# The second MLP's products as 2x2 blocks in seven products over pairs of token tiles

## The diff under test

The first MLP and the attention stay. The second MLP takes two token tiles at a time (a duo, three in all). Weights and inputs are cut into 2x2 blocks, and each block product is computed from seven products of sums of blocks in place of eight (the Winograd form of Strassen's scheme). The `up` phase of a duo goes over eight folds of 256 hidden features, seven products each; the `down` phase then goes over seven products, eight folds each. Every product is six matmuls. GpSimd makes the weight sums and splits them, 88 of 112 during the first MLP and 24 after it; they are stored to DRAM and streamed back, 256 KB per product, into a ring of twelve slots, once for each duo. VectorE and ScalarE form the input sums, combine the products in PSUM (three roles of banks) and square the result; GpSimd makes the sums of hidden blocks for the `down` phase. The output comes out features first and is turned in blocks of 32x32 by VectorE, and stored in pieces of 32 elements. `w_in_hi` and `w_in_lo` get another order of their axes; sizes and splits of the first MLP are otherwise as before.

```diff
+    ROLE = (0, 2, 1, 0, 1, 2, 1)
+    FOLDS = FC // 2
+    DUOS = TILES // 2
+    DUO = 2 * FOLDS * 7
+    SLOTS = 12
+    A_MADE = ((0, 0, None), (3, 1, None), (6, 3, None), (1, 3, (2, 3, ALU.add)), (4, 2, (0, 2, ALU.subtract)),
+              (2, 0, (3, 0, ALU.subtract)), (5, 1, (1, 0, ALU.subtract)))
+    B_MADE = ((0, 0, None), (1, 0, (1, 0)), (2, 0, (3, 0)), (3, 2, None), (6, 0, (2, 0)), (5, 3, None), (4, 1, (3, 1)))
+    A_POS = {k: n for n, (k, _, _) in enumerate(A_MADE)}
+    def up_product(t, i, k):
+        return DUO * t + 7 * i + k
+    def down_product(t, k, i):
+        return DUO * t + 7 * FOLDS + FOLDS * k + i
+    def step_product(r):
+        t, n = divmod(r, 7 * FOLDS)
+        return DUO * t + 7 * FOLDS + n
+    def up_bank(t, i, k):
+        return (5 + 4 * t + 3 * i + ROLE[k]) % 8
+    def down_bank(t, s, k):
+        return (5 + 4 * t + 2 * ROLE[k] + s) % 8
...
+    MADE_IN, count = {}, 0
+    for n, p in enumerate(p for p in range(6, 47) if p % 8 in range(1, 7)):
+        size = (3, 2, 2)[n % 3] if n < 15 else (4, 3)[(n - 15) % 2]
+        MADE_IN[p] = range(count, count + size)
+        count += size
+    MADE_FIRST, MADE_ALL = count, 2 * FOLDS * 7
+    B_FIRST = {41: (0, 1, 2), 42: (3, 4), 43: (5, 6), 44: (7, 8, 9), 45: (10, 11), 46: (12, 13)}
+    B_BEHIND = {j: v for v, j in enumerate((2, 5, 8, 11, 14, 17, 20, 27, 31, 35, 39, 43, 47, 51))}
...
-    w2_dram = nc.dram_tensor("w2_dram", (FC, P, 2, KC, P), F32, kind="Internal").ap()
+    w2_dram = nc.dram_tensor("w2_dram", (2, FOLDS, 7, P, 2, 2 * P), F32, kind="Internal").ap()
...
+            y_raw = sb("y_raw", [P, 2, 2, NT], F32, second)
+            w_ring = sb("w_ring", [P, SLOTS, 2, 2 * P], F32R, second)
+            g_first = sb("g_first", [P, 4, 4, NT], F32, second)
...
+            def load_ring(m):
+                t, n = divmod(m, DUO)
+                down, n = divmod(n, 7 * FOLDS)
+                i, k = (n % FOLDS, n // FOLDS) if down else divmod(n, 7)
+                if t == 0:
+                    u = 7 * (FOLDS * down + i) + A_POS[k]
+                    sp.wait_ge(w2_stored[u % 4], 16 * (u // 4 + 1))
+                if m < SLOTS:
+                    sp.wait_ge(hidden_ready, STEPS - FC + 4 + m + 1)
+                else:
+                    sp.wait_ge(product_done, m - SLOTS + 1)
+                sp.dma_start(w_ring[:, m % SLOTS].bitcast(F32), w2_dram[down, i, k]).then_inc(ring_loaded[m % SLOTS], 16)
...
+            def store_out(o):
+                t, n = divmod(o, 8)
+                block, half = divmod(n, 2)
+                d, side = ((0, 0), (1, 1), (0, 1), (1, 0))[block]
+                row, col = NT * (2 * t + side), P * (2 * d + half)
+                sp.wait_ge(y_turned, o + 1)
+                for a in range(4):
+                    at = slice(32 * a, 32 * a + 32)
+                    sp.dma_start(out[row:row + NT, col:col + P][:, at].rearrange("(j x) b -> x j b", x=32),
+                                 y_stage[at, 2 + o % 2].rearrange("x (j b) -> x j b", b=32)).then_inc(out_stored[o % 2], 16)
...
+            left = MADE_FIRST
+            for t in range(DUOS):
+                for i in range(FOLDS):
+                    for n in range(7):
+                        load_ring(up_product(t, i, n) + SLOTS)
+                        if i == 0 and n == 5 and t > 0:
+                            store_out(8 * t - 2)
+                            store_out(8 * t - 1)
+                    if t == 0 and i == 0:
+                        store(TILES - 1)
+                    if t == 0 and i >= 1:
+                        for u in range(left, min(left + 4, MADE_ALL)):
+                            store_w2(u)
+                            if u % 7 == 6 and u + 1 < MADE_ALL:
+                                load_w2(u // 7 + 1)
+                        left = min(left + 4, MADE_ALL)
+                for j in range(7 * FOLDS):
+                    if step_product(7 * FOLDS * t + j) + SLOTS < DUOS * DUO:
+                        load_ring(step_product(7 * FOLDS * t + j) + SLOTS)
+                    if t + 1 < DUOS and j == 0:
+                        load_y(t + 1, 0)
+                    if t + 1 < DUOS and j == 18:
+                        load_y(t + 1, 1)
+                    if j in (38, 46, 54):
+                        store_out(8 * t + (j - 38) // 4)
+                        store_out(8 * t + (j - 38) // 4 + 1)
+            store_out(8 * DUOS - 2)
+            store_out(8 * DUOS - 1)
+            for s in out_stored:
+                sp.wait_ge(s, 16 * 4 * 4 * DUOS)
...
+            def make_a(u, tiles):
+                n, m = divmod(u, 7)
+                k, at, summed = A_MADE[m]
+                if m == 0:
+                    pool.wait_ge(w2_loaded, 32 * (n + 1))
+                if summed:
+                    one, two, op = summed
+                    pool.wait_ge(w2_split, u)
+                    pool.tensor_tensor(a_blocks[:, at], a_blocks[:, one], a_blocks[:, two], op).then_inc(w2_summed, 1)
+                    pool.wait_ge(w2_summed, 4 * n + m - 2)
+                if tiles > 0:
+                    pool.wait_ge(y_stored[u % 4], 16 * tiles)
+                if u >= 4:
+                    pool.wait_ge(w2_stored[u % 4], 16 * (u // 4))
+                hi, lo = a_made(u)[:, 0].bitcast(F32R), a_made(u)[:, 1].bitcast(F32R)
+                pool.tensor_scalar(hi, a_blocks[:, at], 1.0, 1.0, ALU.mult, ALU.mult).then_inc(w2_hi_ready, 1)
+                pool.wait_ge(w2_hi_ready, u + 1)
+                pool.tensor_tensor(lo, a_blocks[:, at], hi.bitcast(F32), ALU.subtract).then_inc(w2_split, 1)
...
+            def make_t(t, k, i):
+                one, two, at = {1: (1, 0, 0), 2: (3, 0, 0), 4: (3, 1, 1), 6: (2, 0, 0)}[k]
+                before = 7 * FOLDS * t + i + 1
+                if k == 1:
+                    pool.wait_ge(b12_ready, FOLDS * t + i + 1)
+                    pool.wait_ge(step_ready, before)
+                elif k == 2:
+                    pool.wait_ge(b22_ready, FOLDS * t + i + 1)
+                    pool.wait_ge(step_ready, before + FOLDS)
+                elif k == 4:
+                    pool.wait_ge(t_ready[1], FOLDS * t + i + 1)
+                else:
+                    pool.wait_ge(b21_ready, FOLDS * t + i + 1)
+                    pool.wait_ge(step_ready, before + 2 * FOLDS)
+                pool.tensor_tensor(g_block(i, at), g_block(i, one), g_block(i, two), ALU.subtract).then_inc(t_ready[k], 1)
+            for u in range(MADE_FIRST, MADE_ALL):
+                make_a(u, TILES)
+            for t in range(DUOS):
+                for k in (1, 2, 4, 6):
+                    for i in range(FOLDS):
+                        make_t(t, k, i)
...
+            def product_waits(q, k):
+                if k == 3:
+                    pe.wait_ge(p1_copied, q + 1)
+                elif k == 4:
+                    pe.wait_ge(p16_summed, q + 1)
+                elif k == 5:
+                    pe.wait_ge(p15_summed, q + 1)
+                elif k == 6:
+                    pe.wait_ge(c22_ready, q + 1)
+            def up_fold(t, i):
+                q = 10 * t + i
+                if i == 0:
+                    pe.wait_ge(x2_lo_ready, 14 * (t + 1))
+                    if t > 0:
+                        pe.wait_ge(c12_ready, q)
+                if i == 1 and t == 0:
+                    for s in out_copied:
+                        pe.wait_ge(s, 2 * TILES)
+                elif i == 1:
+                    pe.wait_ge(c11_ready, q - 1)
+                if i == 2 and t == 0:
+                    pe.wait_ge(h_copied, STEPS)
+                if i >= 2:
+                    for s in (c11_ready, c12_ready, c21_ready):
+                        pe.wait_ge(s, q - 1)
+                for k in range(7):
+                    m = up_product(t, i, k)
+                    pe.wait_ge(ring_loaded[m % SLOTS], 16 * (m // SLOTS + 1))
+                    product_waits(q, k)
+                    to = psum[:, up_bank(t, i, k)]
+                    for c in range(2):
+                        hi, lo = (w_ring[:, m % SLOTS, part, P * c:P * c + P] for part in range(2))
+                        pe.matmul(to, hi, x2(k, c, 0), start=(k < 3 and c == 0), stop=False, skip_group_check=(k >= 3))
+                        pe.matmul(to, hi, x2(k, c, 1), start=False, stop=False, skip_group_check=(k >= 3))
+                        last = pe.matmul(to, lo, x2(k, c, 0), start=False, stop=(c == 1), skip_group_check=(k >= 3))
+                    last.then_inc(product_done, 1)
+            def down_fold(t, k, i):
+                q, m, r = 10 * t + FOLDS, down_product(t, k, i), 7 * FOLDS * t + FOLDS * k + i
+                if i == 0 and k != 1 and k < 3:
+                    for s in (c11_ready, c12_ready, c21_ready):
+                        pe.wait_ge(s, q - 2 if k == 0 else q - 1)
+                if i == 0 and k == 1:
+                    pe.wait_ge(c11_ready, q)
+                    pe.wait_ge(c12_ready, q - 1)
```

(186 more changed lines are left out.)

253 lines of the change are left out of this document (149 added, 104 removed).

## What the kernel has to compute

```python
x = attn_out.transpose(0, 2, 1, 3).reshape(B * S, H * D)   # 3072 x 512
h = x @ w_in          # first MLP: 512 -> 2048
x = (h * np.cos(h)) @ w_out
h = np.maximum(x @ w2_in, 0.0)   # second MLP
return h * h @ w2_out            # 3072 x 512
```

## Where the time went without the edit

| | before |
|---|---|
| time, median of 3 runs | 1231.38 us (1231.30 to 1232.52) |
| span of the profiled execution | 1231.2 us |
| TensorE (PE) busy | 1204.2 us, 98%, 6096 matmuls |
| VectorE (DVE) busy | 756.1 us, 61% |
| ScalarE (ACT) busy | 542.0 us, 44% |
| GpSimd (POOL) busy | 624.9 us, 51% |
| chain that ended last | PE 89%, DVE 6%, all else 5% |
| DMA | 118.8 MB, 96 GB/s over the span |

### Its profile

How to read it: one execution, slowest core, us unless ns; L and a number is a source line. 1 busy time by engine, 2 the same in 40 slices (tenths; PEclk the granted TensorE clock), 3 DMA queues, 4 the chain that set the end, 5 groups by cost and what they waited for, 6 DMA issues and landing times.

```text
span 1231.2 us, 18012 instructions
## 1 busy us (share of the span) xinstructions
PE 1204.2 (98%) x6096; PEld 978.7 (79%) x6096; DVE 756.1 (61%) x1512; ACT 542.0 (44%) x1116; POOL 624.9 (51%) x689
## 2 busy tenths in 40 slices
PE   6789999999999999999999999999999999999998
PEld 4667778878887888888888888888888888888887
DVE  5589998889899999888888823223323223223222
ACT  4656666557666666666433322222222222222212
POOL 5468867556766566655544433333333333333332
PEclk9999999999999999999999999999999999999999
DMA  5534434334533444343165431231131221312211
GB/s 131 138 73 107 107 103 139 98 90 108 143 100 94 128 119 105 98 119 93 63 195 154 137 114 52 52 111 52 50 113 52 88 76 52 120 43 52 86 44 60
DMA packets 190116, 118.80 MB, mean 96 GB/s; under 512 B 102848, under 2 KB 154176, under 8 KB 190016
## 3 DMA queue, kind: packets, MB, share of 16 engines
q1 hardware_dynamic: 190016, 117.56, 34.4%
HBM read 96.54 MB, written 20.97 MB: 95 GB/s over the span
## 4 chain that ended last, share of the span: by engine, by line
PE 89%; DVE 6%; ACT 1%; DMA 1%; issue 1%; SPq 1%; POOL 1%; DVEq 0%; ACTq 0%; POOLq 0%
PE psum L576 13%; PE psum L578 13%; PE psum L577 13%; PE psum L600 7%; PE psum L601 7%; PE psum L602 7%; PE psum L595 7%; PE psum L597 6%; PE psum L596 6%; PE psum L671 3%; PE psum L635 3%; PE psum L656 2%; DVE act_a L1025 1%; DVE turns L1023 1%; DMA raw<-in_q_dram 1%
## 5 line engine op out<-in xcount | busy, mean ns | idle before, releaser
L490 POOL TENSOR_SCALAR w_out_hi<-w_out_raw 128x512 fp32r<-128x512 f32 x192 | 135.0, 703 | 525.9 <-PE psum L602 312.7
L576 PE MATMUL psum<-x_parts,w_in_hi 128*128 128x512 f32 x768 | 299.6, 390 | 2.8 <-ACT hs L819 2.8
L578 PE MATMUL psum<-x_parts,w_in_lo 128*128 128x512 f32 x768 | 299.0, 389 | 0.0
L577 PE MATMUL psum<-x_parts,w_in_hi 128*128 128x512 f32 x768 | 298.8, 389 | 0.0
L492 POOL TENSOR_TENSOR w_out_lo<-w_out_raw,w_out_hi 128x512 fp32r<-128x512 f32 x192 | 267.4, 1393 | 16.0
L1041 DVE TENSOR_TENSOR g_lo<-act_a,g_hi 128x512 fp32r<-128x512 f32 x192 | 143.4, 747 | 186.9 <-ACT g_hi L831 181.8
L821 ACT ACTIVATE hs<-psum 128x512 f32<-128x512 f32 x96 | 57.4, 598 | 360.4 <-PE psum L578 360.4
L576 PEld LDWEIGHTS psum<-x_parts,w_in_hi 128*128 128x128 f32 x768 | 144.1, 188 | 34.9 <-issue 5.2
L578 PEld LDWEIGHTS psum<-x_parts,w_in_lo 128*128 128x128 f32 x768 | 144.2, 188 | 30.2
L577 PEld LDWEIGHTS psum<-x_parts,w_in_hi 128*128 128x128 f32 x768 | 144.1, 188 | 29.7
L505 POOL TENSOR_SCALAR probs<-probs,row_inv 128x232 f32<-128x232 f32 (+1 forms) x192 | 140.6, 748 | 42.5 <-DVE row_inv L994 42.5
(11 more groups left out here) (75 smaller groups left out, 1622.1 us busy)
## 6 DMA issues: line engine op xcount, KB each, us to landing
w_out_raw<-in_moe_w_out_dram SPq DMA_DIRECT2D x192, 256.0 KB, 2.7
vals<-in_v_dram SPq DMA_DIRECT2D x80, 112.0 KB
w_stage<-in_moe_w_in_dram SPq DMA_DIRECT2D x32, 256.0 KB, 2.9
w_dram<-w_stage SPq DMA_DIRECT2D x16, 512.0 KB, 3.3
y_dram<-y_stage SPq DMA_DIRECT2D x24, 256.0 KB, 3.8
x_raw<-y_dram SPq DMA_DIRECT2D x6, 1024.0 KB, 5.2
out_dram<-y_stage SPq DMA_DIRECT2D x24, 256.0 KB, 3.4
raw<-in_k_dram SPq DMA_DIRECT2D x144, 32.0 KB, 2.2
```

The lines of the kernel that those rows point to most:

```text
L576: pe.matmul(to, hi, x[:, 0, c], start=(c == 0), stop=False)
L577: pe.matmul(to, hi, x[:, 1, c], start=False, stop=False)
L578: last = pe.matmul(to, lo, x[:, 0, c], start=False, stop=(c == KC - 1))
```

## A guess before measuring

The prediction took TensorE to bound the kernel, busy all of the time in the second MLP. 1231 - 65 + 9 + 10 + 5 + 6 + 2 = 1198, taken as 1195 us since some waits overlap, between 1174 and 1228 us.

## Timing with the edit

Run time went up by 6.5%.

| | before | after |
|---|---|---|
| time, median | 1231.95 us (4 runs, 1231.3 to 1232.96) | 1312.74 us (4 runs, 1308.91 to 1315.81) |
| ratio to before, 95% interval | | 1.0646 (1.0628 to 1.0663) |
| span of the profiled execution | 1231.2 us | 1312.4 us |
| matmuls | 6096 | 5808 |

What follows compares the result with a forecast made beforehand.

Steps and rivals of the forecast that it cites:

- Fewer matmuls, 65 us: Second MLP: 2016 matmuls in place of 2304, all on the path that sets the end, 65 us removed.
- The down phases, 10 us for the output stores: Output blocks turned in two buffers: VectorE waits for stores in 128-byte pieces, 10 us over three pairs of tiles.
- The first MLP, 6 us: First MLP: GpSimd gets 112 weight sums and splits, VectorE the input sums; GpSimd has the room, 6 us added.
- Pauses between phases, 9 us: After each up phase VectorE's last operations delay the first down product, some 3 us, three times: 9 us added.
- Output stores and tail, 10 + 5 us: Waits for output stores, 10 us over three pairs of tiles; last blocks summed, turned and stored after the matmuls, 5 us.
- The weight stream, 2 us: Second MLP: weights stream at 193 GB/s, above the 148 GB/s seen; twelve slots should carry it, 2 us added.
- the strongest rival: Second MLP: stream holds only 148 GB/s, 138 us more, about 1304 us; chance of any slower result 0.10.

Runs made afterwards that it cites:

- the test on the kernel before: Kernel before the change, with extra GpSimd subtractions, then multiplications, in the second MLP whose results nobody uses: 1233.4 us, one run, beside 1232.5 us.

## Review

### Why the prediction was wrong

The forecast was 1195 us, 36 us faster; the kernel became 81 us slower, 1312.7 us. With the 65 us of matmuls that it does save, 146 us of new time have to be accounted for. The main cause is work given to GpSimd, which takes turns with VectorE's operations instead of running beside them, while VectorE feeds TensorE. Two groups of it count. With the 96 sums of hidden blocks in the down phases cut to one column, the kernel took 1266.6 us (46 us less), and VectorE's low parts in the second down phase went from 1.1 us on average to 0.69 us. With the weight sums and splits, most of them in the first MLP, cut to one column, it took 1274.8 us (38 us less); how much of that is VectorE slowed and how much is GpSimd late with its own splits was not told apart. Nor were the two groups cut together.

- **Fewer matmuls, 65 us.** This step, 288 matmuls fewer at 0.227 us each, was right: 5808 matmuls for 6096, and an up phase of 336 matmuls takes 80.8 us with its pause, for 76.2 us without any wait.
- **The down phases, 10 us for the output stores.** This is the step that failed first. The prediction priced VectorE's operations at 0.75 us, and of what VectorE and GpSimd do inside these phases it counted only the waits for the stores: GpSimd's 96 sums of hidden blocks have no term at all. The 0.75 us came from a stretch of the kernel before in which the two engines seldom met: 27 of its 36 low parts took 0.69 us. In each down phase GpSimd makes 32 subtractions of 1.6 to 1.7 us; a low part of VectorE beside one takes 1.77 us, for 0.69 us by itself. A product lasts 1.36 us on TensorE, so VectorE falls behind: TensorE waited 53.9 us for low parts (pauses and late inputs included), and the phases took 108, 107 and 91 us for 76 us of matmuls, 77 us lost. Up to 14 us of the 77 is the clock, an estimate from the 0.94, 0.95 and 0.98 granted in these phases. With GpSimd's sums cut short 28 us of the 77 stay. Made by VectorE itself, the same sums left the kernel at 1273.6 us, with VectorE busy 12 us less in the second down phase although it had 32 operations more.
- **The first MLP, 6 us.** This step failed too: the term was 50 us, seam included. "GpSimd has the room" looked at its busy share (65%) and not at what its work does to VectorE, which stood at 88%; nor at GpSimd's own lateness: TensorE waited for split weights twice, up to 5.3 us. A weight sum with its split also took it about 2.0 us on average, not the 1.6 us estimated. With w_out kept split in DRAM, which takes 80 splits from GpSimd and leaves the weight sums, the change alone came to 1272.0 us. The last 14 us of the 50 stay when the weight sums are cut short; 4.5 us of it is a wait of TensorE for the low parts of the input sums (9.0 us in the kernel after), which the prediction had in its list without a price. The rest was not taken apart.
- **Pauses between phases, 9 us.** Right for the pause itself, VectorE's last operations ahead of each down phase: 2.7 us, three times. Missing were the waits for the inputs of the next pair of tiles, loaded only when the down phase begins: ScalarE stood for 12 us, TensorE for 5.9 and 4.5 us. With these loads earlier, the first low parts ahead of the pause, and the wait for the input sums loosened, on top of the sums made by VectorE, 21 us came back (1273.6 to 1252.6 us).
- **Output stores and tail, 10 + 5 us.** Right in size: with each output block stored in wide rows the kernel took 1300.4 us, 12 us less, and the tail grew by 4.4 us (3.2 to 7.6 us).
- **The weight stream, 2 us, and as the strongest rival, 138 us.** The rival named, a stream held at 148 GB/s, was the wrong one. The up phases drew 201 to 255 GB/s at a DMA share of 0.72 to 0.77; beside the pause, the later two have 1.5 us each of idle time, and that is a wait for VectorE's sums. With half the bytes the kernel still took 1307.8 us. That the rival's 1304 us lies near the measured 1312.7 us is luck: its mechanism didn't occur, and with the prediction's other terms kept it adds up to 1334 us (1198 - 2 + 138).
- **What the idea is worth.** With the hidden sums on VectorE, the waits moved and w_out kept split, the kernel took 1215.6 us, 1.3% under the kernel before (ratio 0.9871, 0.9855 to 0.9888). 65 us of matmuls are removed and 17 us of them arrive.

### What to carry to other kernels

Before work is given to an idle GpSimd, look at what VectorE does at that moment: the price is not GpSimd's busy time but what it adds to each VectorE operation with both inputs in SBUF, and it counts where VectorE feeds the engine that bounds the kernel. A duration taken from a stretch where the two hardly overlap doesn't hold where they do. The mean can hide it: look at the smallest and the largest duration of a group (0.68 and 0.93 us behind a mean of 0.75 us here). Then price the work on VectorE as well, which was the cheaper place here. When a scheme saves matmuls by adding sums, price the sums by phase against the length of one product (here 1.36 us), not against the span.

### What the runs showed of the hardware

- VectorE and GpSimd took turns: with both inputs in SBUF a 128x512 subtraction of VectorE went from 0.69 us to 1.77 us beside a subtraction of GpSimd, with nothing in between, and when both ran one after another they started 1.7 us apart. GpSimd's own went up too (1.16 us in the test on the kernel before, 1.6 to 1.7 us in the down phase). VectorE's sums with one input in PSUM stayed at 0.68 us, and ScalarE's casts at 0.61 us. GpSimd operations with a single input slowed VectorE's square as those with two did (1.00 and 1.01 us for 0.73 us).
- DMA carried 255 GB/s on average over an up phase, at a share of 0.77, in transfers of 256 KB, while TensorE was busy for 83.9 of 87.4 us; the highest rate that the prediction had seen was 148 GB/s at a share of 0.50.
- An idle stretch of TensorE cost more than its length: after the wait of 4.5 us at 1037 us the following matmuls started 0.43 us apart until 1040.8 us, and the clock granted from 1037.6 to 1040.6 us was 0.50 (1.2 GHz, the lower of its two levels); afterwards they started 0.23 us apart at 1.00 (2.4 GHz). The granted clock of that down phase was 0.95 of full speed, for 1.00 in the up phases on both sides of it.
